# The linear-attention tiles after the first in two chunks of 64 tokens, with the state's rows in the same products as the probabilities

### What is the reference?

```python
def _attn_ref(q, k, v, alpha):
    for t in range(S):
        state = alpha[:, :, t, :, None] * state + np.einsum('bhd,bhe->bhde', k[:, :, t], v[:, :, t])
        y[:, :, t] = np.einsum('bhd,bhde->bhe', q[:, :, t], state)

def _moe_ref(x, w_in, w_out):
    h = x @ w_in
    g = h - np.tanh(h)
    return g @ w_out

def _moe2_ref(x, w_in, w_out, alpha):
    h = x @ w_in
    g = np.maximum(h, 0.0) + alpha * np.minimum(h, 0.0)
    return g @ w_out
```

### What was edited?

For tiles 1 to 5 the last of the seven levels is left out: each tile is treated as two chunks of 64 tokens. Rows of the tensor engine that the probabilities of a chunk leave free (64 to 111 for chunk 0, 0 to 47 for chunk 1) hold the state: ScalarE copies the state into those rows of the chunk's values (`place`), the grown queries go into the same rows of `prob`, and one set of products per chunk gives the outputs. VectorE scales the state and adds a chunk's sums twice per tile. `state_products` forms the sums of this tile's chunk 0 and of the last tile's chunk 1 in one go, on 64 rows each, for tiles 1 to 5; it stands at half slot 25 or 23 and the outputs three and five half slots later. The score groups of tiles 2 to 5 start two half slots earlier. The first tile is as before, but for the order of heads.

```diff
-GROUPS = (1, 3, 4, 5, 6, 7, 8)
-E_SLOTS = {1: (3, 7, 13, 16, 19, 21, 24), 2: (3, 7, 12, 15, 18, 20, 22), 3: (3, 7, 12, 15, 18, 20, 22),
-           4: (3, 7, 12, 15, 18, 20, 22), 5: (3, 7, 12, 15, 17, 20, 22)}
-ST_SLOTS = (2, 1, 1, 1, 1)
-Y_AT = 27
-Y_BLOCK = LAYER[Y_AT + 1][1] + 1
+CHUNK = C // 2
+LATER_LEVELS = LEVELS - 1
+GROUPS = (1, 3, 4, 5, 6, 7)
+E_SLOTS = {1: (3, 7, 13, 16, 18, 20), 2: (1, 5, 10, 13, 16, 18), 3: (1, 5, 10, 13, 16, 18),
+           4: (1, 5, 10, 13, 16, 18), 5: (1, 5, 10, 13, 16, 18)}
+ST_AT = {1: 25, 2: 23, 3: 23, 4: 23, 5: 23}
+FIRST_ST = 2
+Y_BEHIND_ST = (3, 5)
+SPLIT_BESIDE = {a: ST_AT[a] + Y_BEHIND_ST[1] for a in ST_AT}
...
-    slots[E_SLOTS[a][GROUPS.index(7)] + 2].append(("prepare", 0))
-    slots[Y_AT] += [("Y", b) for b in range(B)]
+    seven, st = E_SLOTS[a][-1], ST_AT[a]
+    slots[seven].append(("prepare", 0))
+    slots[seven + 1].append(("turn", 0))
     if a < TILES - 1:
-        slots[Y_AT] += [("turn", b) for b in range(B)]
-        slots[Y_AT + 3] += [("scale", 0)]
+        slots[seven + 2].append(("turn", 1))
+    slots[st].append(("ST", 0))
+    if a > 1:
+        slots[st].append(("add", 1))
+    slots[st] += [("place", 0)]
+    slots[st + 1] += [("scale", 0), ("add", 0), ("place", 1)]
+    for chunk, behind in enumerate(Y_BEHIND_ST):
+        slots[st + behind].append(("Y", chunk))
+    if a < TILES - 1:
+        slots[-1].append(("scale", 1))
     return slots
...
+            def loads_beside(a):
+                sp.wait_ge(st_done, LANES + a - 1)
+                sp.wait_ge(turned[0], 2 * a)
+                move_k_turned(0)
+                if a < TILES - 1:
+                    sp.wait_ge(q_copied, Q_COPIED * a)
+                    sp.wait_ge(q_last, Q_LAST * a)
+                    load_q(a + 1)
+                    sp.wait_ge(tree_made[LANES], LATER_TREE * a)
+                    sp.wait_ge(left_copied[LANES], LEFT_COPIES * a)
+                    sp.wait_ge(k_grown[LANES], K_GROWN * a)
+                    load_alpha(a + 1)
+                    sp.wait_ge(turned[1], 2 * a)
+                    load_k(a + 1)
+                sp.wait_ge(st_done, LANES + a)
+                load_v(1, a)
+                if a < TILES - 1:
+                    move_k_turned(1)
+                    sp.wait_ge(ld_kT[0], MOVES * 16 * a)
+                    load_odd(a + 1)
+                    sp.wait_ge(y_chunk, 2 * a - 1)
+                    load_v(0, a + 1)
...
-            def y_of_state_both(b):
...
-            def y_of_state_one(b, two):
...
-            def y_batch(to, b, with_state):
...
-            def y_product(a, b):
...
+            def outputs(a, chunk):
+                n = a - 1
+                if chunk == 0:
+                    pe.wait_ge(q_last, Q_LAST * a)
+                    pe.wait_ge(q_copied, Q_COPIED * a)
+                    pe.wait_ge(placed[LANES], PLACED * a)
+                    pe.wait_ge(copied[LANES], LATER_COPIES * a)
+                    pe.wait_ge(state_added[0], len(U_ADDS[0]) * a)
+                else:
+                    pe.wait_ge(x_made, 2 * a)
+                pe.wait_ge(ld_v_chunk[chunk], 16 * a)
+                pe.wait_ge(state_placed, PLACES * (2 * n + chunk + 1))
+                for b in range(B):
+                    for c, (hd, pr, i, quad, col, width) in enumerate(CUTS):
+                        first = CHUNK * (KT * (b % 2) + i)
+                        mm = pe.matmul(Y_BANK[chunk][b // 2][32 * quad:32 * quad + width, first:first + CHUNK],
+                                       v_s[chunk][:, PAIRS * VP * b + col:PAIRS * VP * b + col + width],
+                                       prob[:, H * b + 2 * pr + hd, CHUNK * chunk:CHUNK * chunk + CHUNK],
+                                       start=c < 4, stop=(c == len(CUTS) - 1), skip_group_check=True)
+                mm.then_inc(y_chunk, 1)
...
-            def state_product(a, lane):
...
+            def state_products(a):
+                pe.wait_ge(ld_kT[0], MOVES * 16 * a)
+                past(pe, ld_kT[1], MOVES * 16 * (a - 1))
+                pe.wait_ge(ld_v_chunk[0], 16 * a)
+                pe.wait_ge(copied[LANES], LATER_COPIES * a)
+                pe.wait_ge(masked[LANES], MASKED * a)
+                pe.wait_ge(q_last, Q_LAST * a)
+                for step, pair in enumerate(zip(U_ORDER[0], U_ORDER[1])):
+                    if step == U_SHARED and a > 1:
+                        pe.wait_ge(first_sums, a - 1)
+                    for chunk, x in enumerate(pair):
+                        if chunk == 1 and a == 1:
+                            continue
+                        rows = slice(CHUNK * chunk, CHUNK * chunk + CHUNK)
+                        for bank, first, es in u_places(chunk, x):
+                            for hh in range(2):
+                                v_first = VP * x + D * hh
+                                mm = pe.matmul(U_BANK[bank][64 * hh:64 * hh + 64, first:first + es.stop - es.start],
+                                               kT_later[rows, hh, :, x],
+                                               v_s[chunk][rows, v_first + es.start:v_first + es.stop], start=True, stop=True)
+                            if chunk == 1 and x == X - 1 and bank == 1:
+                                mm.then_inc(first_sums, 1)
                 mm.then_inc(st_done, 1)
...
+                    if what == "prepare":
+                        act.wait_ge(q_grown[LANES], LATER_Q_GROWN * (n + 1))
+                        past_outputs(act, a)
+                        for chunk in range(2):
+                            for hh in range(2):
+                                to, frm = queries(chunk, hh), q_w[64 * hh:64 * hh + 64, :, hh, :]
+                                first = CHUNK * chunk
+                                act.activation(to[:, :, 0:NEAR], frm[:, :, first:first + NEAR], ACT.Copy).then_inc(q_copied, 1)
+                    if what == "place":
+                        if i == 0:
+                            state_ready(act, a)
+                            act.wait_ge(st_done, LANES)
+                            past(act, y_chunk, 2 * (a - 1) - 1)
                         else:
+                            act.wait_ge(state_added[0], len(U_ADDS[0]) * a)
+                            act.wait_ge(state_cleared, 1)
+                            past(act, y_chunk, 2 * (a - 1))
+                        rows = slice(64, 64 + D) if i == 0 else slice(0, D)
+                        to = v_s[i][rows, :].rearrange("p (x c) -> p x c", x=X)
+                        act.activation(to[:, :, 0:D], state[0:D, :, :], ACT.Copy).then_inc(state_placed, 1)
+                        act.activation(to[:, :, D:2 * D], state[64:64 + D, :, :], ACT.Copy).then_inc(state_placed, 1)
+                        act.activation(to[:, :, LATE:VP], state[64:64 + D, :, 0:VP - LATE], ACT.Copy).then_inc(state_placed, 1)
+                    if what == "Y" and i == 0:
+                        act.wait_ge(y_chunk, 2 * n + 1)
+                        past(act, x_hi_made, x_parts(n) if n else 0)
+                        past(act, x_lo_made, x_parts(n) if n else 0)
+                        for pair in range(2):
+                            act.activation(x_in[:, :, 2 * pair:2 * pair + 2, :], banked(Y_BANK[0][pair]),
+                                           ACT.Copy).then_inc(x_made, 1)
...
+            def grow_to_end():
+                for chunk in range(2):
+                    for hh in range(2):
+                        rows, first = slice(64 * hh, 64 * hh + 64), CHUNK * chunk
+                        right = q_w[rows, :, hh, first + NEAR:first + CHUNK]
+                        by = left_totals(None, LATER_LEVELS)[rows].rearrange("p (x n) -> p x n", n=2)[:, :, chunk]
+                        dve.tensor_tensor(queries(chunk, hh)[:, :, NEAR:CHUNK], right,
+                                          by.unsqueeze(2).to_broadcast([64, X, NEAR]), ALU.mult).then_inc(q_last, 1)
...
                     if what == "turn":
+                        dve.wait_ge(k_grown[LANES], K_GROWN * a - 1 + i)
+                        dve.wait_ge(tree_made[LANES], LATER_TREE * a)
+                        dve.wait_ge(left_copied[LANES], LEFT_COPIES * a)
+                        for part in range(2):
+                            xs = slice(XL * part, XL * part + XL)
+                            dve.transpose(
+                                k_turned[:, 2 * i:2 * i + 2, :].rearrange("p n (f x) -> p x n f", x=X)[:, xs],
+                                k_t[:, :].rearrange("p (x n t) -> p x n t", x=X, n=NB)[:, xs, 2 * i:2 * i + 2, :]
+                            ).then_inc(turned[i], 1)
+                    if what == "scale":
+                        state_ready(dve, a)
+                        dve.wait_ge(state_placed, PLACES * (2 * n + i + 1))
                         if i == 0:
+                            dve.wait_ge(tree_made[LANES], LATER_TREE * a)
+                        else:
```

(121 more changed lines are left out.)

278 lines of the change are left out of this document (120 added, 158 removed).

### Where does the old version spend its time?

How to read it: one execution, slowest core, us unless ns; L and a number is a source line. 1 busy time by engine, 2 the same in 40 slices (tenths; PEclk the granted TensorE clock), 3 DMA queues, 4 the chain that set the end, 5 groups by cost and what they waited for, 6 DMA issues and landing times.

```text
span 925.3 us, 22784 instructions
## 1 busy us (share of the span) xinstructions
PE 904.3 (98%) x9915; PEld 744.6 (80%) x9915; DVE 564.8 (61%) x724; ACT 327.2 (35%) x536; POOL 210.1 (23%) x193
## 2 busy tenths in 40 slices
PE   4799999999999999999999999999999999999998
PEld 3688788888888888887888888888888888888886
DVE  7888848656874776487344465555555555555553
ACT  6853633254344425433544521211211211212211
POOL 7654505332350434044214510000000000000000
PEclk8599999999999999999999999999999999999999
DMA  8532072034205312420081020100100100200000
GB/s 275 159 135 98 2 217 83 3 76 143 82 3 138 123 40 60 161 81 2 2 276 66 1 69 0 42 26 0 68 0 0 68 0 0 68 0 0 35 1 34
DMA packets 24965, 61.05 MB, mean 66 GB/s; under 512 B 3216, under 2 KB 11408, under 8 KB 22352
## 3 DMA queue, kind: packets, MB, share of 16 engines
q1 hardware_dynamic: 24672, 59.07, 20.3%
q10 hardware_dynamic: 208, 0.72, 0.2%
HBM read 46.15 MB, written 9.44 MB: 60 GB/s over the span
## 4 chain that ended last, share of the span: by engine, by line
PE 96%; POOL 1%; issue 1%; DMA 1%; ACT 1%; DVE 0%; POOLq 0%; DVEq 0%
PE ph L798 28%; PE ph L746 15%; PE acc L807 14%; PE acc L811 14%; PE acc L808 14%; PE ps L567 4%; PE ps L650 1%; POOL k_t L1354 1%; PE ps L561 1%; DMA q_early<-q 1%; PE ps L554 1%; PE py L650 1%; PE ph L650 0%; PE py L729 0%; POOL k_t L1347 0%
## 5 line engine op out<-in xcount | busy, mean ns | idle before, releaser
L1015 ACT ACTIVATE g_hi<-g 128x512 fp32r<-128x512 f32 x192 | 121.2, 631 | 424.2 <-PE acc L811 335.5
L1274 DVE TENSOR_TENSOR g_lo<-g,g_hi 128x512 fp32r<-128x512 f32 x192 | 142.1, 740 | 193.8 <-ACT g_hi L1015 193.1
L807 PE MATMUL acc<-g_hi,w_lo 128*128 128x512 f32 x576 | 226.3, 393 | 0.0
L798 PE MATMUL ph<-x_hi,w_hi 128*128 128x512 f32 x576 | 224.5, 390 | 0.0
L798 PE MATMUL ph<-x_lo,w_hi 128*128 128x512 f32 x576 | 224.3, 389 | 0.0
L811 PE MATMUL acc<-g_lo,w_hi 128*128 128x512 f32 x576 | 224.3, 389 | 0.0
L808 PE MATMUL acc<-g_hi,w_hi 128*128 128x512 f32 x576 | 224.2, 389 | 0.0
L746 PE MATMUL ph<-x_hi,w_lo 128*128 128x512 f32 (+1 forms) x579 | 165.6, 394 | 0.6 <-DVE w_lo L1249 0.5
L807 PEld LDWEIGHTS acc<-g_hi,w_lo 128*128 128x128 f32 x576 | 108.1, 188 | 23.0
L798 PEld LDWEIGHTS ph<-x_hi,w_hi 128*128 128x128 f32 x576 | 108.1, 188 | 22.9
L798 PEld LDWEIGHTS ph<-x_lo,w_hi 128*128 128x128 f32 x576 | 108.1, 188 | 22.8
(11 more groups left out here) (154 smaller groups left out, 624.6 us busy)
## 6 DMA issues: line engine op xcount, KB each, us to landing
v_t<-v SPq DMA_DIRECT2D x6, 1024.0 KB, 6.4
a_t<-alpha SPq DMA_DIRECT2D x5, 1024.0 KB, 7.3
k_t<-k SPq DMA_DIRECT2D x5, 1024.0 KB, 5.2
x<-x_out SPq DMA_DIRECT2D x6, 768.0 KB, 8.1
x_in<-x SPq DMA_DIRECT2D x6, 768.0 KB, 4.9
kT<-trees SPq DMA_DIRECT2D x64, 64.0 KB, 2.0
q_w<-q SPq DMA_DIRECT2D x10, 384.0 KB, 5.4
out<-prob SPq DMA_DIRECT2D x5, 768.0 KB, 3.8
```

Source lines behind the costliest of these rows:

```text
L798: mm = pe.matmul(ph[:, f % 2, :], w_hi[:, f, kt * 128:(kt + 1) * 128], x[:, kt, :], start=False, stop=(x is x_lo and kt == KT - 1))
L807: pe.matmul(acc[:, m, :], w_lo[:, f, part], g_hi[:, f % 2, :], start=(f == 0), stop=False)
L1015: act.activation(g_hi[:, f % 2, :], g[:, f % 2, :], ACT.Copy).then_inc(g_hi_made, 1)
L1274: dve.tensor_tensor(g_lo[:, f % 2, :], g[:, f % 2, :], g_hi[:, f % 2, :].bitcast(F32), ALU.subtract).then_inc(g_lo_made, 1)
```

### How fast was the old version?

| what | before |
|---|---|
| median of 3 runs | 928.18 us (926.62 to 928.49) |
| the profiled execution: its own time, its span | 926.99 us, 925.3 us |
| TensorE (PE) busy | 904.3 us, 98% of the span |
| VectorE (DVE) busy | 564.8 us, 61% |
| ScalarE (ACT) busy | 327.2 us, 35% |
| GpSimd (POOL) busy | 210.1 us, 23% |
| granted TensorE clock, mean | 0.987 |
| PE busy in the stretches 206 to 291, 291 to 376, 376 to 461 us | 85.00 of 85.00 us in each |
| one half slot of the dense layers on PE: first start 279.85 us, first start of the next 281.89 us | 2.04 us |
| chain that ended last, share by engine | PE 96% |

### What was predicted before the run?

TensorE was taken to bound the kernel where the change acts. Savings of 13.5 us for five tiles, less 1 for the sums and 4 for waits, gave about 8.5 us faster: 919.5 us, range 914 to 925.

### What happened to the run time?

Change in run time: +5.2%.

The changed kernel took 974.99 us (median, 974.54 to 977.83) against 927.74 us (926.62 to 928.49) of the kernel before in the same comparison: a ratio of 1.052 (95% interval 1.049 to 1.054), 47 us slower. The profiled executions have spans of 973.2 and 925.3 us.

A forecast was written before the change was run, and what follows sets the result against it.

The forecast's parts named there:

- new waits: TensorE in tiles 2 to 5, behind the state's sums: stands about 1 us each, 4 us in all; nearly nothing in tile 1.
- state's sums: Run for four and a half tiles instead of four, on quarters of the array: 1 us more in all.
- products with the state: Removed on TensorE in each later tile: 2.0 us saved per tile.
- group 8: Removed on TensorE in each later tile: about 1.1 us saved with its tail, plus some 0.15 us to switch.
- one more switch: Second output block on TensorE in each later tile: adds about 0.2 us.
- The value products: Each later tile: 64 products of 128 columns, 3.6 us, become 128 of 64 columns, costing 3.9 us.
- Additions, copies and scaling behind the sums: Chain from the sums to chunk 0's outputs: 6.9 us, of which three half slots of about 2.04 us hide 6.1.
- Late loads of chunk 1's values: Way to slower: these or the chain cost over 3 us per later tile, time near 940 us; slower had 0.06.
- Each new wait of TensorE lengthens the run: Later tiles, TensorE busy the whole time: products taken out shorten the run, new waits lengthen it.

### Why was the prediction wrong?

The prediction was 919.5 us (914 to 925), 8.5 us faster; measured were 974.99 us, 47 us slower than before. The main cause: TensorE, which before had stood idle only 0.5 us between 50 and 560 us, stood 32.3 us, and 18.2 us of that in three pauses of 7.1, 6.8 and 4.4 us in which its own instructions were not there, behind 3.3 MB of transfers requested right ahead of the new blocks. With those transfers requested behind the outputs instead, 0.8 us of the pauses was left, though the kernel still took 973.95 us, as the next tile's first scores then stood 15.9 us; with 1.5 MB of the transfers requested some ten half slots earlier, 7.8 us of pauses were left, and the kernel took 962.02 us. That it was instructions is read from where the pauses lie, with TensorE's records (products, weight loads, steps of its sequencer) counted in order of their start. Between 50 and 560 us the seven traces, of the changed kernel and of its six variants, have 21 stops of 0.5 us or more with no releaser around the sums and outputs, and two that the profile puts down to VectorE; all 23 stand in front of records 6849, 7105, 9665, 9921, 12481 or 12737, on one grid of 256. The only other stops of that length with no releaser are six at a tile's first scores, in the two kernels that request its inputs late.

Two terms of the prediction's sum failed. Its new waits, "4 us in all" and all of them behind the state's sums, were 32.3 us of waits in the end, none of them for what the sums feed; and the sums, put at 1 us more, cost 14.6 us more.

The difference of the two profiled spans, 47.9 us, by terms:

| term | us | from |
|---|---|---|
| three pauses for TensorE's own instructions | +18.2 | waits of TensorE |
| waits for the moved keys, four of 1.9 | +7.7 | the same |
| wait for the weights' low parts (`w_lo`) in tile 1 | +3.7 | 4.2 instead of 0.5 |
| four waits of 0.5 for VectorE's g | +2.1 | the same |
| state's sums: 4.06, 4.13, 4.08, 4.19, 4.16 instead of four of 1.5 | +14.6 | timeline |
| dense products at half clock | about +14 | time from start to start beyond 0.227 us each, summed |
| products with the state and group 8 gone, five tiles | -15.5 | 2.0 and 1.1 each |
| output blocks 3.9 instead of 3.6, one more switch | about +2.5 | timeline |
| sum | about +47 | |

Point by point:

- Removed per tile, 2.0 us of products with the state and 1.1 of group 8: this held, neither is in the timeline after.
- The value products, now 128 of 64 columns, at 3.9 us: this held, 2.00 and 1.92 us, 3.92 together.
- The state's sums at 1 us more in all: this failed, they cost 14.6 us more. The prediction counted products and took over the pace of the old ones. The new ones read their key weights 16 elements apart. With the weights read side by side and nothing else changed, a block at full clock went from 4.16 to 2.12 us and the kernel to 968.23 us. By that, some 10 of the 14.6 us are the step (an estimate, five blocks at 2.12 us each being 10.6 us). The other 4.6 us are the new form itself, and in it the fifth block, of tile 1: it has half the products, was counted as half, and took as long as a whole one, 4.06 us and 2.12 us.
- Additions, copies and scaling behind the sums at 6.9 us, 0.8 more than three half slots hide, so about 1 us of waiting in four tiles: the chain was right and its effect wrong. From the end of the sums at 299.94 to the last addition at 306.76 us are 6.8 us, but TensorE did not wait for it: three half slots took 7.3 us, since the clock was down in the first of them. With the weights read side by side it did wait, 0.7 us in each of three tiles.
- What the prediction did not look at was the chain ahead of the sums. From the end of group 7 to the start of the sums of tile 3 there are 12.3 us: 1.1 until VectorE starts, 2.8 of growing queries, 2.0 of transposition, 5.0 for eight requests of 0.6 us and 1.4 from the last request to its landing. Five half slots take 10.2 us. TensorE waited 1.9 us in four tiles. With sums and outputs one half slot later these waits were gone and the kernel took 962.74 us.
- Late loads of chunk 1's values were named as a way to the other side. The transfers were the right place to look, but not that wait: the values were never what TensorE waited for. The bunch of transfers held back its instructions. The Trainium skill (Runtime: NRT & Kernel Launch, "Instruction fetch mechanics") says that programs are fetched in blocks of 16 KiB, 256 instructions, by a DMA queue of the sequencer and calls the cost "mostly hidden". The 16 KB packets of the instruction queue inside the pauses, and the places of the pauses, whole multiples of 256 records apart, agree with the first part; the three pauses, 18.2 us in this kernel, do not agree with the second.
- Each new wait of TensorE lengthens the run: this was taken as one for one. The longer stops also cost speed: the mean granted clock of the 6.5 us behind the pause of 6.8 us was 0.54, where these stretches ran at 1.00 before, and about 14 us of the loss is dense work done at the lower level in stretches of this kind. The clock fell once without a stop too, behind tile 1's block of sums, 4.06 us of small products on a quarter of the array. What share of the 14 us belongs to the stops and what to the blocks of small products was not separated.
- Two waits were not foreseen and not tested, 5.8 us together. In tile 1 TensorE stood 4.2 us for `w_lo`, which VectorE made at 109.2 us, behind 2.8 us of growing queries and 3.9 us of transpositions that now stand ahead of it; before, it made it at 106.4 us. And in four tiles it stood 0.5 us for VectorE's g. Both stayed at that size in all variants with the transfers ahead of the outputs; with the transfers behind them the second was 0.3 us.

The three repairs do not add up. Later sums, keys side by side and early requests gave 12, 7 and 13 us each alone, 32 us, and 25 us together (950.29 us), because pauses for TensorE's own instructions, 17.0 us, were there again when it ran faster. What is left over the kernel before, 23 us, is 23.3 us of waits, about 8 us of dense work at half clock and 4.6 us of sums, less the gain of about 13 us in the other products. No version tried here was faster than the kernel before.

### What carries over to other kernels?

When one engine is busy all the time, fewer instructions on it help only as long as everything that feeds it stays ahead: count the chain into each moved block as well as the one out of it, in half slots and with the time of each DMA request. Look at what is being transferred while the engine runs through many small instructions: the program itself comes by DMA, and a pause without a releaser in the middle of a straight run of products is its mark, the more so where such pauses lie a whole multiple of 256 records apart. Cost a new matmul by its layout and not by its count: where weights are read with a step, take the load's duration from a row with the same step, or treat it as unknown. And a stop of TensorE can be paid twice, once as the stop and once in the clock behind it, as here behind the long pauses.

### What did the runs show of the hardware that was not expected?

- TensorE stood up to 7.1 us for its own instructions. The pauses were 7.1, 6.8 and 4.4 us with 3.3 MB queued just before, 4.0, 2.9 and 0.9 us with 1.8 MB, and one of 0.8 us with these transfers later; none in the last tile, which has no such transfers. Tile 1 has them and no pause; why is not shown. With the sums faster and one half slot later, the pauses were 17.0 us with 1.8 MB ahead and 4.2 us with none of it ahead. They stand in front of TensorE's records 6849, 7105, 9665, 9921, 12481 and 12737, a grid of 256.
- Weight loads of 64 rows by 64 columns took 203 ns (median) with a step of 16 float32 elements and 135 ns with none, both at full clock; two such loads belong to one float32 product. A block of 68 products on both row halves and one of 34 on a single half took the same 4.1 us, and with the weights side by side the same 2.1 us, so the row halves ran beside each other. The blocks with the step took 4.06 us at a mean granted clock of 1.00 and 4.19 us at 0.64.
- A transposition of 128x512 by VectorE that writes with a step of 16 elements took 1.07 us (median of 18), where one that writes blocks of 32 side by side took 0.67 us in the kernel before (median of 16). A request of 64 KB took the queue 0.6 us, so eight in a row, 5.0 us, were longer than the landing of one, 2.0 us.
- The granted clock, at full speed from 42 us on before, fell nine times between 50 and 560 us after the change: behind the wait of 4.2 us, within or just behind the three pauses, within the four blocks of sums that stand behind a wait of 1.9 us, and behind tile 1's block of sums, 4.1 us of small products with no wait before it. With the four waits of 1.9 us gone it fell six times.
